# TensorE's pair body of a routed expert layer in three conditional bodies, and a single tile's last transposes in two parts

**Profiler page.** The page is one execution under the profiler, slowest core; times in us unless marked ns, Lnnn a source line. Parts: engine busy times, 40 slices in busy tenths (PEclk is TensorE's granted clock), DMA queues, the critical chain, the costliest instruction groups (busy, mean ns, idle before and its releaser), DMA issues.

```text
span 597.4 us, 11768 instructions
## 1 busy us (share of the span) xinstructions
PE 576.2 (96%) x3995; PEld 497.3 (83%) x3995; DVE 358.2 (60%) x1061; ACT 269.9 (45%) x672; POOL 155.9 (26%) x253
## 2 busy tenths in 40 slices
PE   8999999999999999999999999998999899899994
PEld 7787888888888888988888899987989789789882
DVE  5878786575556555765566446466639376488310
ACT  6865654343433334433423131134638376498321
POOL 5423542222121222222213100005112235324010
PEclk9999999999999999999999999999999999899997
DMA  7635443001052302010000150026849779789000
GB/s 195 151 97 164 141 116 80 2 19 39 24 172 71 89 19 71 19 37 19 37 8 11 42 171 1 1 83 189 244 177 338 280 198 364 224 285 302 19 25 16
DMA packets 73357, 67.78 MB, mean 113 GB/s; under 512 B 42900, under 2 KB 49060, under 8 KB 73280
## 3 DMA queue, kind: packets, MB, share of 16 engines
q1 hardware_dynamic: 68464, 57.50, 31.0%
q0 software_dynamic: 3760, 9.03, 5.4%
q10 hardware_dynamic: 1056, 0.26, 0.2%
HBM read 58.01 MB, written 12.06 MB: 117 GB/s over the span
## 4 chain that ended last, share of the span: by engine, by line
PE 84%; DVE 6%; issue 4%; ACT 3%; DMA 1%; POOL 0%; SPq 0%; DVEq 0%; POOLq 0%; ACTq 0%
PE bank L1117 22%; PE bank L1119 22%; PE bank L1118 22%; PE bank L1107 9%; PE bank L1161 4%; PE bank L1192 4%; PE bank L1265 1%; ACT wh L807 1%; DVE fw L1747 1%; DVE fw L1752 1%; DMA fw<-y_scratch,mask 1%; DVE wl L1520 1%; DVE fw L1563 1%; DVE rw L1541 1%; DMA o_sb<-in_q_dram 1%
## 5 line engine op out<-in xcount | busy, mean ns | idle before, releaser
L1117 PE MATMUL bank<-rw,wh 128*128 128x256 f32 x512 | 149.2, 291 | 0.0
L1117 PE MATMUL bank<-wh,rw 128*128 128x512 f32 (+1 forms) x368 | 144.9, 394 | 3.4 <-DVE rw L1758 1.6
L1119 PE MATMUL bank<-rw,wl 128*128 128x256 f32 x512 | 144.6, 282 | 0.0
L1118 PE MATMUL bank<-rw,wh 128*128 128x256 f32 x512 | 144.3, 282 | 0.0
L1119 PE MATMUL bank<-wh,rw 128*128 128x512 f32 (+1 forms) x368 | 141.4, 384 | 0.0
L1118 PE MATMUL bank<-wl,rw 128*128 128x512 f32 (+1 forms) x368 | 141.2, 384 | 0.0
L954 ACT CAST rw<-fw 128x256 fp32r<-128x256 f32 x95 | 38.6, 406 | 142.8 <-DVE fw L1752 139.5
L1117 PEld LDWEIGHTS bank<-rw,wh 128*128 128x128 f32 x512 | 97.0, 189 | 2.9 <-DVE rw L1601 0.2
L1118 PEld LDWEIGHTS bank<-rw,wh 128*128 128x128 f32 x512 | 97.0, 189 | 1.7
L1119 PEld LDWEIGHTS bank<-rw,wl 128*128 128x128 f32 x512 | 96.9, 189 | 0.0
L1520 DVE TENSOR_TENSOR wl<-fw,wh 128x512 fp32r<-128x512 f32 x120 | 76.7, 683 | 11.8 <-ACT wh L807 10.7
(11 more groups left out here) (142 smaller groups left out, 692.5 us busy)
## 6 DMA issues: line engine op xcount, KB each, us to landing
fw<-in_moe_w_dram SPq DMA_DIRECT2D x95, 256.0 KB, 5.5
v_raw<-in_moe_w_dram SPq DMA_DIRECT2D x22, 256.0 KB, 5.5
fw<-in_moe_w_in_dram SPq DMA_DIRECT2D x16, 256.0 KB, 3.2
fw<-in_moe_w_out_dram SPq DMA_DIRECT2D x16, 256.0 KB, 2.8
y_scratch<-fw SPq DMA_DIRECT2D x12, 256.0 KB, 2.0
out_dram<-v_or_route SPq DMA_DIRECT2D x12, 256.0 KB, 3.5
v_raw<-in_v_dram SPq DMA_DIRECT2D x11, 256.0 KB, 3.2
o_sb<-in_q_dram SPq DMA_DIRECT2D x11, 256.0 KB, 3.3
```

The source lines that it names most:

```text
L1117: pe.matmul(dst, ah, bh, start=start, stop=False, skip_group_check=True)
L1118: pe.matmul(dst, ah, bl, start=False, stop=False, skip_group_check=True)
L1119: return pe.matmul(dst, al, bh, start=False, stop=stop, skip_group_check=True)
```

**Starting point.**

| what | value |
|---|---|
| time, median of 3 runs | 598.19 us (597.43 to 598.73) |
| the profiled execution's own time | 599.18 us |
| its span | 597.4 us |
| TensorE matmul (PE) busy | 576.2 us, 96% |
| VectorE busy | 358.2 us, 60% |
| ScalarE busy | 269.9 us, 45% |
| GpSimd busy | 155.9 us, 26% |
| mean granted TensorE clock | 0.992 |

**Computes.**

```
expert_idx = argmax(x @ w_gate, axis=1)           # x: 1536 x 512, E = 8
gate_w     = softmax probability of that expert
for each expert e (at most 384 tokens each):
    h = max(x_e @ w1[e], 0)                        # 512 -> 1024
    y = h @ w2[e]                                  # 1024 -> 512
out[token] = gate_w[token] * y[its place]
```

**Patch.** In TensorE's program the single tile's body is moved between the pair's hidden part and the rest of the pair. The rest of the pair and the third tile get conditions of their own. The order of the work within each kind of expert is as before. In `hidden_T` the last half of a single tile waits for the ReLU of its first quarter ahead of two transposes, and for that of the second quarter ahead of the other two (before, for both ahead of all four).

```diff
             def hidden_T(i, c, skipped=0):
                 e, j = ITEMS[i]
-                pe.wait_ge(expert_hidden_by_act, HS * e + (6 + c if j else 1 + 3 * c))
+                pe.wait_ge(expert_hidden_by_act, HS * e + (6 + c if j else 1 + 2 * c))
                 for f in range(NF2 // 2):
+                    if j == 0 and c == 1 and f == NF2 // 4:
+                        pe.wait_ge(expert_hidden_by_act, HS * e + 4)
...
+            def single_rest(e):
+                first = TPE * e
+                hidden_T(first, 0)
+                next_tile(e, 2)
+                next_second_tile(e)
+                single_quarter(first, 0)
+                single_quarter(first, 1)
+                if e + 1 < E:
+                    hidden_T(first, 1, 4)
+                else:
+                    expert_out(first, 2, range(0, 2))
+                    hidden_T(first, 1)
+                    expert_out(first, 2, range(2, NF2))
+
+            def third_rest(e):
+                third = TPE * e + 2
+                expert_in(third, 0)
+                expert_in(third, 1)
+                expert_out(third - 1)
+                hidden_T(third, 0)
+                hidden_T(third, 1)
+                if e + 1 == E:
+                    keep_busy(10, H_BANK[0])
+                    expert_out(third)
...
                 with busy.over(e, 1):
                     for b in range(1, 4):
                         pair_in(e, b)
+                with pe.Else():
+                    single_rest(e)
+                with busy.over(e, 1):
                     with busy.over(e, 2):
                         slot_T(first + 2)
                         next_tile(e, 0)
+                    if e + 1 < E:
+                        with pe.Else():
+                            next_tile(e, 1)
+                        next_second_tile(e)
+                    expert_out(first)
+                with busy.over(e, 2):
+                    third_rest(e)
+                if e + 1 == E:
                     with pe.Else():
-                        next_tile(e, 1)
-                    next_second_tile(e)
-                    expert_out(first)
-                    with busy.over(e, 2):
-                        expert_in(first + 2, 0)
-                        expert_in(first + 2, 1)
-                        expert_out(first + 1)
-                        hidden_T(first + 2, 0)
-                        hidden_T(first + 2, 1)
-                        if e + 1 == E:
-                            keep_busy(10, H_BANK[0])
-                            expert_out(first + 2)
-                    if e + 1 == E:
-                        with pe.Else():
+                        with busy.over(e, 1):
                             expert_out(first + 1, 1)
-                with pe.Else():
-                    hidden_T(first, 0)
-                    next_tile(e, 2)
-                    next_second_tile(e)
-                    single_quarter(first, 0)
-                    single_quarter(first, 1)
-                    if e + 1 < E:
-                        hidden_T(first, 1, 4)
-                    else:
-                        expert_out(first, 2, range(0, 2))
-                        hidden_T(first, 1)
-                        expert_out(first, 2, range(2, NF2))
```

**Predicted.** TensorE was taken to bound the experts' stage. Of 1.55 + 3.7 + 0.6 = 5.9 us to be had, it took 4.2 for the stops and 0.6, less 0.8: 4.0 us, so 594.2 us, range 592.2 to 598.0 us.

**After the run.** New time over old: 0.9960, so close to no change.

The changed kernel takes 596.01 us (median of 22 runs, 595.19 to 598.00), the kernel before, run between them, 598.40 us (596.86 to 601.27). The ratio is 0.9960, with a 95% interval of 0.9948 to 0.9971: 2.4 us faster. The profiled execution took 596.48 us, its span is 594.8 us.

What follows compares the result with a forecast made beforehand.

Steps and rivals of the forecast that it cites:

- The stops come from jumps over code that isn't run: Ahead of the third expert's first matmul (1.55 us) and fifth's transposes (2.02 us): TensorE stops after jumps; shorter stop less often.
- the second stop costs 3.7 us: Ahead of the fifth expert's transposes: 2.02 us stopped, plus 1.7 us lost to a 0.68 clock over 5.3 us.
- two of four transposes fit into each wait for the ReLU: Single tile's last quarter, three places, 1.4 us of waits: two transposes at 0.11 us fit into each, 0.6 us gained.
- the new jumps make one more stop of about 1.5 us: Jumps mid-pair and behind the three singles with a successor: one new stop of about 1.5 us, 0.8 us deducted.
- no wait for weights stands in the stage: Experts' stage: TensorE bounds it, runs nearly without gaps and has no wait for weights; no size given.
- two stops without a releaser stand in the old order: Two stops with no releaser but "issue": 1.55 us before the third expert's first matmul, 2.02 us before the fifth's transposes.

Runs made afterwards that it cites:

- two-part transposes alone: The kernel before with only the single tile's last-half transposes split behind two waits, TensorE's bodies in their old order: 598.26 us, ratio 0.9987.

**Why the prediction was right in kind and too high in size.**

The main cause of the 2.4 us is that at two places TensorE's sequencer, which issues its instructions, no longer jumps far over code that an expert doesn't run, and so no longer waits for instructions until TensorE has run dry. In the old order the two jumps in a row from a pair into the third expert (197 and 50 instructions) ended in a branch of 5.22 us, and the jump over the fifth expert's pair code (349) in one of 5.94 us; TensorE ran dry behind them for 1.55 and 2.02 us. In the new order these branches take 1.83 and 0.33 us, and both stops are gone. The old order with only the first pair of jumps shortened to 83 and 50, and all code from there on in its place, had a branch of 0.41 us, no stop, and ran 1.8 us faster (ratio 0.9970, 0.9954 to 0.9985). The new order with 256 never-run instructions put into the fifth expert's jump had a branch of 4.07 us and lost the whole gain (0.9994, 0.9973 to 1.0014), though its one profile, of a fast execution, shows a stop of only 0.14 us. The wait itself is in the records: every branch over 0.45 us in the experts' stage, 46 in ten profiles, ends 1.34 to 1.55 us behind the landing of a 16 KB packet of TensorE's instructions.

- **The stops come from jumps over code that isn't run, and shorter ones stop less.** Right for the two stops. The Trainium skill ("Runtime: NRT & Kernel Launch", Instruction fetch mechanics) has a taken branch out of the pages at hand wait for a fetch; the traces agree, with the packet's landing ahead of the end of each long branch. Length alone isn't the rule. The longest jumps, of 349 instructions and more, took 3.5 to 5.9 us, but in the sixth expert one of 349 took 0.7 us. Most shorter ones took 0.2 to 0.4 us, or up to 2.2 us where a packet was still under way, but in the new order one of 145 took 2.97 us, and 4.11 us in a second execution. The prediction saw only the two that showed. The branch records of the old order have two more, of 3.61 and 3.50 us, which stopped nothing in the profile because the sequencer is ahead; with both visible stops cut from the old order the first of these took 4.93 us and stopped TensorE for 1.00 us. The new order shortens all four, and makes two long ones in the sixth expert, of 2.78 and 2.97 us, which stopped nothing in one execution and 0.58 us in another.
- **That the second stop costs 3.7 us, 1.7 of it by the half clock behind it.** So it was in the one profile before, and in the profile after all of it is gone. But it isn't what an average execution pays: with the two-part transposes alone the same stop was 0.70 us with the full clock, with the third expert's jumps shortened 0.53 us. This term of the sum was mis-sized; a single execution's clock window was taken for a fixed price. Cutting this jump alone, from 349 to 91, removed the stop and didn't move the time clearly (0.9994, 0.9964 to 1.0023).
- **That two of four transposes fit into each wait for the ReLU, 0.2 us three times.** The wait fell from 0.47 to 0.26 us, as forecast, but beside the new order the profiles show little of it left: with four transposes behind the wait the stop for the branches was 0.24 us, with two 0.52 us. The two-part transposes alone gave 0.9987 (0.9966 to 1.0008), which the runs can't tell from nothing.
- **That the new jumps make one more stop of about 1.5 us, counted at 0.8.** This step failed. There are three, of 0.52, 0.59 and 0.54 us, one behind each single tile with a successor, 1.65 us together. They aren't long jumps but three short branches (0.33, 0.22 and 0.07 us behind the first) in a place where TensorE has just waited for the ReLU, so that no queued matmuls hide them. With the code behind the singles left out they vanish.
- **That no wait for weights stands in the stage.** True of the kernel before, but the sum had no term for what an earlier TensorE meets in the sixth expert, weights that haven't landed: without the branches behind the singles it waited 1.70 us there for the ReLU against 0.26 us, while ScalarE waited 2.1 us for weights. So gains on TensorE's side were given back there in part.
- **That two stops without a releaser stand in the old order.** So it was in the profile before. Four other profiles of the old order, each with a small edit, had one more in the sixth expert, of 0.61 to 1.03 us, in straight code and 1.3 to 1.4 us behind the landing of an instruction packet; five of the new order had none such.

The forecast of 594.2 us was 1.8 us too low and its range held. Both mis-sized terms, the second stop too dear and the new stops too cheap, push the forecast the same way. How the gain divides between the two stops isn't settled: the kernel with both jumps cut came out at 0.9984 with an interval of 4 parts in a thousand.

**What to carry to other kernels.**

Where an engine's program has bodies under conditions, look up the records of its branches, not only the stops: a branch of 3.6 us that stops nothing is one slow fetch from stopping. Put the bodies in such an order that what is jumped over at one go is short, and put tests of conditions where the engine has matmuls queued, not right behind a wait. Where bodies that aren't run follow one another, look at what is passed in a row and not only at each jump. Before pricing a stop with its clock window, look at a second execution.

**What the runs showed of the hardware.**

A long branch waits for one packet of instructions. Its time has three parts: until the packet starts (up to 3.6 us), the packet's transfer (0.9 to 1.4 us), and 1.34 to 1.55 us from its landing to the branch's end. In the three kernels where the jump of 349 into the fifth expert took 5.94, 4.54 and 4.45 us, the packet started 3.61, 2.20 and 1.76 us behind the branch. Of the old order's long jumps, with the one made long in the new, six found the DMA engines 0 to 7% busy and took 3.50 to 3.77 us; eleven found them over 80% busy and took 3.6 to 5.9 us. None of the six stopped TensorE, and of the eleven all but the two shortest did, so among these jumps the stops came only beside busy DMA engines. Two stretches from a branch's start to its packet's start show it, of the fifth and of the eighth expert (kernel before; the DMA share is the last figure but one):

```profile
509.70:513.30 3.60, 3.60 (x17) 3.00 (x16) 1.76 (x3) 1.03 (x2) 0.00 (x0) 1.00 0.82 249
575.10:576.10 1.00, 1.00 (x6) 0.83 (x5) 0.00 (x0) 0.00 (x0) 0.00 (x0) 1.00 0.00 0
```

That the traffic is the cause of the late start wasn't tested by a run of its own.

The sequencer runs ahead of TensorE, and a branch shows only by what it exceeds that lead. Behind matmuls of 512 columns the stop was the branch less 3.8 to 3.9 us six times in five kernels: 4.07 gave 0.14, 4.13 gave 0.20, 4.45 gave 0.53, 4.54 gave 0.70, 4.93 gave 1.00 and 5.94 gave 2.02 us. A seventh, of 4.11 us, gave no stop, so the lead isn't quite fixed. Into the third expert, with another branch just ahead, it was the branch less 3.67 us (5.22 gave 1.55, 5.46 gave 1.79, 5.56 gave 1.89). One product of 12 matmuls behind a wait the lead was 2.8 us (3.08 gave 0.32, 3.34 gave 0.58), and right behind a wait for the ReLU it is near zero.

A branch that isn't taken took 0.06 to 0.09 us, a taken one that waited for no packet 0.21 to 0.42 us. The Trainium skill ("Advanced Engine Details and Errata", Control Flow Timing) has a compare-and-branch at about 108 ns; here the measured values decide, and they lie on both sides of it.

A stop was followed by about 3.4 us of half clock in some executions (behind 2.02, 1.89 and 1.34 us) and by full clock in others (behind 1.55 and 1.79 us). And 6.8 us of half clock ahead of the experts, in the kernel after, had no idle time over 0.42 us at its start or in the 15 us before it.
